# Order of the gate weights' loads, sums and stores among the transfers of an attention head

## The edit

On SyncE the loads of a step go ahead of the masks' transfers and the store goes behind the move of q; SyncE's wait for the store at the end of a head is dropped. On GpSimd the sums go behind the splits of q, k and v, and wait there for the store of the step before; the counter of the stores is raised by one ahead of the loop so that the first step's wait is for a positive value. SyncE waits for the last store ahead of the first load of the gated layer.

```diff
@@ SyncE, attention(i, first, last, making) @@
                 for s in range(2):
-                    if s or not first:
-                        move_masks(2 * i + s + 1, 1 - s)
                     if making:
                         load_made(i - 1, s)
                     if s or not first:
+                        move_masks(2 * i + s + 1, 1 - s)
+                    if s or not first:
                         spread_reciprocals(2 * i + s - 1, i + (s - 1) // 2, 1 - s, first)
                     load_v(i + 1, s, False)
-                    if making:
-                        store_made(i - 1, s)
                     move_k(2 * i + 2 + s, s)
                     if not last:
                         load_qk(i + 2, s, False)
                     move_q(2 * i + 2 + s, i + 1, s)
+                    if making:
+                        store_made(i - 1, s)
                     store_reciprocals(2 * i + s)
-                    if making:
-                        sp.wait_ge(made_stored, 16 * (2 * i + s - 1))
-                        sp.sem_inc(sp_held, 1)
...
             sp.wait_ge(wp_mm, FK)
+            sp.sem_inc(made_stored, 1)
             with sp.Fori(1, FG + 1) as i:
                 attention(i, False, False, True)
...
             sp.wait_ge(qk_split, HEADS)
+            sp.wait_ge(made_stored, 16 * GATE_STEPS + 1)
             load_gate(0)
@@ GpSimd, make_sums(n) @@
                 pool.wait_ge(made_loaded, 32 * n + 32)
+                pool.wait_ge(made_stored, 16 * n + 1)
                 held()
@@ GpSimd, attention(i, first, last, parts, making) @@
                     m = 2 * i + s
-                    if making:
-                        make_sums(2 * (i - 1) + s)
                     if last and s == 0:
...
                     elif not last:
                         split_v(m + 1, i + 1, 0, False)
+                    if making:
+                        make_sums(2 * (i - 1) + s)
                     if s == 0 and not first:
                         x_scale(i - 1, 0)
```

## The computation

```python
q_bits = (np.einsum('bhsd,dk->bhsk', q, proj) > 0)      # k_bits likewise; buckets from the bits
mask = q_bucket[:, :, :, None] == k_bucket[:, :, None, :]
scores = np.where(mask, scale * np.matmul(q, k.transpose(0, 1, 3, 2)), -1000000000.0)
attn = np.exp(scores - np.max(scores, axis=-1, keepdims=True))
attn = attn / (np.sum(attn, axis=-1, keepdims=True) + 1e-09)
x = tokens(np.matmul(attn, v))                          # 1536 x 512

x = ((x @ moe_w1) * (x @ moe_w2) @ moe_w3) @ moe_w_out  # w1, w2: 512 x 1024

p = domain_probs / (domain_probs.sum(-1, keepdims=True) + 1e-09)
for e in range(4):
    out += p[:, e:e + 1] * (np.maximum(x @ moe2_w1[e], 0.0) @ moe2_w2[e])
```

## The kernel as it stood

| What | Value |
|---|---|
| Time, median of 3 runs | 1008.03 us (1006.23 to 1008.8) |
| Time of the profiled execution | 1011.16 us |
| Its span | 1009.0 us |
| Busy, share of span: TensorE | 97% |
| VectorE, ScalarE, GpSimd | 59%, 45%, 35% |
| Stretch 200 to 220 us (gate weights beside the heads): TensorE busy, granted clock, DMA share | 16.40 us of 20, 0.91, 0.60 |
| Stretch 260 to 280 us (no gate weights): the same | 20.00 us of 20, 1.00, 0.47 |
| Four sums of a step on GpSimd (L683, L684, L687, L690), mean of one | 733, 730, 727, 726 ns |
| Splits of a head on GpSimd (L612, L615, L624, L626), mean of one | 837, 1838, 505, 1010 ns |

### One profiled run, no edit

The page is one execution under the profiler, slowest core; times in us unless marked ns, Lnnn a source line. Parts: engine busy times, 40 slices in busy tenths (PEclk is TensorE's granted clock), DMA queues, the critical chain, the costliest instruction groups (busy, mean ns, idle before and its releaser), DMA issues.

```text
span 1009.0 us, 15543 instructions
## 1 busy us (share of the span) xinstructions
PE 977.6 (97%) x5332; PEld 912.9 (90%) x5332; DVE 590.9 (59%) x930; ACT 458.1 (45%) x844; POOL 355.6 (35%) x346
## 2 busy tenths in 40 slices
PE   8998888889999999999999999999999999999998
PEld 6888887888999999999998898989989899898997
DVE  5777577677997776176946344463544535345342
ACT  4368467567887564354643150431404215052230
POOL 1213433536674521133445061340603416034130
PEclk9999799999999999999999999999999999999999
DMA  8544555655443532020120110201101011010103
GB/s 225 127 103 105 152 132 145 160 133 140 107 100 117 184 110 74 22 90 1 43 63 22 42 42 1 63 21 43 43 1 62 21 42 42 0 63 21 42 9 118
DMA packets 93603, 76.40 MB, mean 76 GB/s; under 512 B 34288, under 2 KB 79344, under 8 KB 93552
## 3 DMA queue, kind: packets, MB, share of 16 engines
q1 hardware_dynamic: 93552, 75.73, 27.3%
HBM read 54.56 MB, written 7.39 MB: 61 GB/s over the span
## 4 chain that ended last, share of the span: by engine, by line
PE 85%; SPq 4%; DMA 4%; issue 3%; POOL 2%; DVE 1%; POOLq 0%; DVEq 0%
PE ps L344 24%; PE ps L346 24%; PE ps L345 24%; PE ps L1617 3%; DMA made_raw<-in_moe_w 3%; SPq L393 3%; PE ps L1603 2%; PE ps L1606 2%; PE ps L1632 2%; PE ps L1634 2%; PE ps L1583 1%; DMA w_more<-in_moe_w 1%; POOL q_main L612 1%; PE ps L1573 1%; DMA k_cross<-q_cross 1%
## 5 line engine op out<-in xcount | busy, mean ns | idle before, releaser
L752 POOL TENSOR_TENSOR v_sum<-kept,kept 128x384 f32<-128x384 f32 x48 | 49.5, 1031 | 350.8 <-ACT kept L914 350.6
L914 ACT COPY kept<-ps 128x384 f32<-128x384 f32 x144 | 68.6, 479 | 212.8 <-PE ps L346 211.9
L1470 DVE SCALAR_TENSOR_TENSOR acc<-ps,gate,acc 128x512 f32<-128x512 f32 (+1 forms) x97 | 72.2, 744 | 139.7 <-PE ps L346 139.7
L345 PE MATMUL ps<-v_lo,hid_hi 128*128 128x512 f32 (+1 forms) x388 | 150.2, 387 | 0.0
L344 PE MATMUL ps<-v_hi,hid_hi 128*128 128x512 f32 (+1 forms) x388 | 150.2, 387 | 0.0
L346 PE MATMUL ps<-v_hi,hid_lo 128*128 128x512 f32 (+1 forms) x388 | 150.1, 387 | 0.0
L1156 DVE TENSOR_SCALAR_CACHE_REDUCE expo<-ps 128x768 f32<-128x768 f32 x96 | 91.8, 956 | 60.7 <-PE ps L1606 60.4
L859 ACT CAST pT_hi<-ps 128x768 fp32r<-128x768 f32 x96 | 76.5, 797 | 57.8 <-PE ps L1617 57.4
L1318 DVE TENSOR_TENSOR u_sum<-ps,kept 128x384 f32<-128x384 f32 x48 | 26.8, 557 | 121.7 <-PE ps L346 121.7
L1170 DVE TENSOR_TENSOR pT_lo<-ps,pT_hi 128x768 fp32r<-128x768 f32 x96 | 91.5, 953 | 6.7 <-ACT pT_hi L859 6.0
L845 ACT ACTIVATE expo<-expo,neg_max 128x768 f32<-128x768 f32 x96 | 90.3, 941 | 4.9 <-DVE expo L1156 4.8
(11 more groups left out here) (169 smaller groups left out, 2367.9 us busy)
## 6 DMA issues: line engine op xcount, KB each, us to landing
w_raw<-gate_sums SPq DMA_DIRECT2D x16, 512.0 KB, 3.5
e_raw<-in_moe_w SPq DMA_DIRECT2D x64, 128.0 KB, 2.3
v_raw<-in_moe_w SPq DMA_DIRECT2D x32, 256.0 KB, 3.5
w_raw<-in_moe_w SPq DMA_DIRECT2D x48, 128.0 KB, 3.5
made_raw<-in_moe_w SPq DMA_DIRECT2D x16, 256.0 KB, 3.1
gate_sums<-made SPq DMA_DIRECT2D x8, 512.0 KB, 2.9
raw_qk<-in_q SPq DMA_DIRECT2D x16, 192.0 KB, 3.4
raw_qk<-in_k SPq DMA_DIRECT2D x16, 192.0 KB, 3.6
```

The costliest lines, as they stand in the source:

```text
L345: nc.tensor.matmul(out_ps, lhs_hi, rhs_lo, start=False, stop=False, skip_group_check=onto)
L752: nc.gpsimd.tensor_tensor(v_sum[:, :], kept[s][1][:, :], kept[s][2][:, :], ALU.add).then_inc(v_done, 1)
L914: nc.scalar.copy(kept[s][n][:, :], ps[4 * s + n][:, 0:HALF]).then_inc(kept_done, 1)
L1470: nc.vector.scalar_tensor_tensor(acc[:, t, cols], down_bank(h, t, n)[:, cols], gate_f[:, bass.ds(t * E + e, 1)], acc[:, t, cols], ALU.mult ...
```

## Expected

The prediction took a closed loop of masks, gate-weight load, sums and split, not TensorE, to bound heads 2 to 9. From 1008 us it took 37 and added back 6: 977 us, range 970 to 989.

## On the chip

New time over old: 0.9661, so faster.

The changed kernel takes 974.38 us (median of 4 runs, 974.08 to 975.53) against 1008.41 us of the kernel before (median of 4, 1006.23 to 1012.18). The ratio is 0.9661, with a 95% interval of 0.9631 to 0.9691: 3.4% less, 34 us.

A forecast was written before the change was run, and what follows sets the result against it.

The forecast's parts named there:

- TensorE does not set the period of these heads: In attention heads 2 to 9, seven periods take 18.8 us each, against 14.1 us later without gate weights.
- The size of what could be had: Surplus of seven periods over the 14.1 us floor, 33 us, plus some 4 us for the first head: 37 us.
- What would not come back: Masks queue on SyncE behind the last sum, a store and two loads: 0.8 us per head, 6 us in all.
- The change cuts this loop: Masks, gate-weight load, GpSimd sums, then split: early loads and sums behind splits open it; SyncE stops waiting for the store's landing.
- The earlier loads: Gate-weight loads, 3.27 us each, would be issued nearly a head before the four GpSimd sums that need them.

## Looking back

### Why the prediction was right, and where its reason fell short

**The main cause.** In the kernel before, two orders could each close a loop round a head that carries gate weights: on GpSimd the sums stood between their load and the head's split, and on SyncE the store, which waits for the last sum, stood ahead of the moves of that split. Either loop alone holds a head at about 18 us, where TensorE needs 14.1. The runs show that the full gain needs both opened: with the sums alone moved the kernel took 1008.35 us, with the store alone moved 1008.77 us, and with both moved and the loads left behind the masks 976.14 us, against 974.38 us for the whole change. One case stays open: the loads moved alone were not run. Store and loads moved, with the sums still in front, gave 2.1%, and there the store's new place may have counted for little, so the loads alone might give much of it.

| Moved | Time, us | Ratio to before (95%) |
|---|---|---|
| sums alone | 1008.35 | 0.9974 (0.9953 to 0.9995) |
| store alone | 1008.77 | 0.9999 (0.9983 to 1.0015) |
| sums and loads | 1007.35 | 0.9973 (0.9953 to 0.9994) |
| sums and loads, and SyncE's wait for the landed store dropped | 1006.97 | 0.9977 (0.9958 to 0.9995) |
| store and loads | 988.59 | 0.9794 (0.9756 to 0.9832) |
| sums and store | 976.14 | 0.9673 (0.9634 to 0.9712) |
| all three | 974.38 | 0.9661 (0.9631 to 0.9691) |

**TensorE does not set the period of these heads: right.** The forecast read this from seven periods of 18.8 us beside later ones of 14.1 us. After the change nine periods that held the gate weights' heads shrank from 166.1 to 130.9 us. Those 35.1 us are the whole gain of the span (35.3 us), and TensorE's busy share went from 97% to 99%.

**The size of what could be had: right.** The forecast put the surplus over the floor at 37 us. Nine periods of 166.1 us, less nine of 14.1, are 39 us.

**What would not come back: somewhat too large.** The forecast kept 6 us for masks that come later, behind one store and two loads more. Nine periods of 130.9 us, less nine of 14.1, leave 4 us, of which 2.6 us are four waits of TensorE for masks. The mechanism is the one forecast: in every second head the chain runs from the last sum over the store and the loads to the masks, and such a head takes 14.8 us beside 14.1. With both sizes the forecast came to 977 us; it measured 974.38.

**"The change cuts this loop": the step that was incomplete.** The forecast named one loop, masks, load, sums, split, and credited the cut to the earlier load and to sums behind the splits. It gave the store's new place no share, only the end of the wait for its landing. The runs say otherwise. The earlier load and later sums without the new place of the store gave 1007.35 us: in that trace a split ended at 185.38 us and its move went out at 194.66, behind the store, so the masks were late and TensorE stood 26.1 us for them. Dropping the wait for the landing as well changed nothing (1006.97 us). The second loop could not be seen in the chain of the kernel before as a piece of its own: its sums stood ahead of the split, so the store went out before the split's first part was done (issued at 213.97 us, that part done at 214.49) and held nothing. It opens up as a cost only when the sums move. The number came out right because the change moved the store too, not because the forecast had priced it.

**The earlier loads.** The forecast had each load issued nearly a head before its sums; it was 9.5 us (177.59 to 187.05). With sums and store moved the earlier loads are worth nothing that can be measured, since a load behind the masks still lands before the sums begin. Of the pairs run, they count only where the sums stay in front: store alone 0.9999, store and loads 0.9794. There the four masks' issue (3.1 us) has left the loop: the chain of that run, from one load's issue at 184.71 to the next at 200.45 us, holds no mask. The Trainium skill, DMA: Bandwidth & Descriptors, section Rules for kernel authors, advises to issue a DMA early and to wait on its semaphore late. Here waiting late alone (the sums moved) gave 0.3%, and with the store moved too 3.3%; issuing early as well added nothing that can be measured (3.4% for all three).

**The clock.** The granted clock was 0.91 from 200 to 220 us before, a stretch partly at 1.2 GHz in which TensorE was busy 16.40 of 20 us and else stood waiting for the splits, and 1.00, 2.4 GHz throughout, after, and four projections went from as much as 1.65 to 0.70 us. In the run with the sums alone moved the loop of 18.3 us held no TensorE work at all while the clock stood at 0.91 from 180 to 200 us. There the lower clock came with the waits and did not set the period. The kernel before shows the same in two of its heads. Its chain (100 to 440 us; start us, us, what) runs from one split to the next through moves, masks, load and sums, with no piece of TensorE between them:

```profile
158.56 0.83 POOL q_main L612
...
161.43 3.20 DMA k_cross<-q_cross
...
170.47 3.42 DMA made_raw<-in_moe_w
...
177.00 0.83 POOL q_main L612
```

That head took 18.4 us, and the one from 195.40 us, likewise without TensorE, 18.3. Other heads, whose chain does hold TensorE's pieces, took no longer (18.1 to 18.4 us); only the two from 99.91 us on did (21.0 and 19.5 us), with products 0.32 us apart. From these periods the clock's own share of the 35 us is estimated at some 4 us.

### What to carry to other kernels

Where engines work their lists in order, look for the round trip that crosses two lists, and move everything that waits for side work behind the main chain's issues on every engine, in one change: here the sums alone were worth 0.3% and the store alone nothing, and both were worth 3.3%. A half that gives nothing on its own is therefore no proof that it is idle; put it back from the full change before dropping it. A store belongs behind the moves for the wait in front of it; what its bytes cost the moves was not measured apart.

### What the runs showed that was not expected

A loop can close over two heads: with the store ahead of the moves the heads alternated between 23.5 and 14.2 us, and TensorE waited only in every other one, so the mean of 18.8 us hides where the wait is. The changed kernel still alternates a little, 14.8 and 14.1 us, and in the longer of its heads lie the 4 us that did not come back.

Issues, not bytes, fill much of SyncE's list. In the changed kernel the 16 issues of the head from 176.21 us on add up to 9.0 us of a period of about 14.1 us, and the four masks of 18 KB take 3.0 us of it, each more than the store of 512 KB (0.38 us). The Trainium skill, DMA: Bandwidth & Descriptors, section Issuing engines are not separate DMA queues, says that the sequencer's time to start a DMA is usually small beside the DMA itself. For the masks here it is not: the last one, issued at 181.22 us, had landed 1.96 us later, and 0.71 us of that was its issue.
